# Two expert layers behind an attention stage: the second layer's logits made slot by slot in the first expert layer and carried in its rows

**Profiler page.** The page is one execution under the profiler, slowest core; times in us unless marked ns, Lnnn a source line. Parts: engine busy times, 40 slices in busy tenths (PEclk is TensorE's granted clock), DMA queues, the critical chain, the costliest instruction groups (busy, mean ns, idle before and its releaser), DMA issues. The chain is left out here.

```text
span 1040.4 us, 18088 instructions
## 1 busy us (share of the span) xinstructions
PE 889.1 (85%) x6192; PEld 725.4 (70%) x6193; DVE 277.9 (27%) x486; ACT 304.5 (29%) x488; POOL 288.6 (28%) x339
## 2 busy tenths in 40 slices
PE   1368999997993799999999999566599999999993
PEld 1157888786993577878778788343587877878772
DVE  5449579685637000000000000014400000000000
ACT  5667687783520111111111111021011111111110
POOL 7644645743001221212212122000211222212221
PEclk9569999998996899999999999878699999999997
DMA  9144473722227132414324413053141110101100
GB/s 279 24 121 99 116 177 73 171 54 46 54 55 257 37 118 74 154 37 148 117 70 156 147 60 140 11 176 129 32 149 32 38 38 30 44 30 38 38 30 22
DMA packets 116870, 94.21 MB, mean 91 GB/s; under 512 B 92332, under 2 KB 106708, under 8 KB 116816
## 3 DMA queue, kind: packets, MB, share of 16 engines
q1 hardware_dynamic: 109584, 72.42, 23.4%
q0 software_dynamic: 7232, 21.05, 6.3%
HBM read 79.29 MB, written 15.34 MB: 91 GB/s over the span
## 5 line engine op out<-in xcount | busy, mean ns | idle before, releaser
L1355 PE MATMUL e_ps_h<-e_x_t,all_w 128*128 128x128 f32 x2592 | 303.0, 278 | 0.0
L1355 PEld LDWEIGHTS e_ps_h<-e_x_t,all_w 128*128 128x128 f32 x2592 | 298.2, 194 | 0.8 <-issue 0.8
L1364 PE MATMUL e_ps_y<-all_w,e_h 128*128 128x384 f32 x864 | 287.6, 486 | 0.0
L1364 PEld LDWEIGHTS e_ps_y<-all_w,e_h 128*128 128x128 f32 x864 | 160.0, 190 | 100.1
L1328 DVE TENSOR_SCALAR e_y<-e_ps_y,all_gate 128x384 f32<-128x384 f32 x54 | 33.3, 617 | 574.7 <-PE e_ps_y L1364 574.7
L1315 ACT ACTIVATE e_h<-e_ps_h 128x512 f32<-128x512 f32 x108 | 64.5, 597 | 236.7 <-PE e_ps_h L1355 236.7
L1305 ACT COPY e_x_t<-e_ps_x 128x384 f32<-128x384 f32 x56 | 26.8, 479 | 310.4 <-PE e_ps_x L1343 310.4
L1284 POOL DMA_INDIRECT x_dram<-e_y,e_to x29 | 30.0, 1035 | 225.3 <-DVE e_y L1328 225.3
L1284 POOL DMA_INDIRECT out_dram<-e_y,e_to x25 | 25.9, 1036 | 192.0 <-DVE e_y L1328 192.0
L1270 POOL DMA_INDIRECT e_x<-x_dram,e_of x59 | 62.8, 1064 | 49.5 <-POOL e_of L1267 49.5
L722 PE MATMUL at_ps_s<-at_q_t,at_k_t 96*128 96x128 f32 x384 | 52.5, 282 | 6.8 <-DVE at_scores L599 5.5
(11 more groups left out here) (185 smaller groups left out, 935.5 us busy)
## 6 DMA issues: line engine op xcount, KB each, us to landing
all_w<-in_moe_w_dram SPq DMA_DIRECT2D x22, 1536.0 KB, 10.1
at_re<-in_a_re_dram SPq DMA_DIRECT2D x12, 384.0 KB, 3.8
at_im<-in_a_im_dram SPq DMA_DIRECT2D x12, 384.0 KB, 4.4
at_q<-in_q_dram SPq DMA_DIRECT2D x12, 384.0 KB, 4.9
at_k<-in_k_dram SPq DMA_DIRECT2D x12, 384.0 KB, 5.1
at_vb<-in_v_dram SPq DMA_DIRECT2D x24, 192.0 KB, 3.4
at_vs<-in_v_dram SPq DMA_DIRECT2D x48, 96.0 KB, 3.1
x_dram<-at_x SPq DMA_DIRECT2D x48, 96.0 KB, 2.2
```

Of the source, the lines that this page charges most:

```text
L1355: last = nc.tensor.matmul(ps_h[f // FB][:, f % FB * P:(f % FB + 1) * P], w1_sb[:, b, c, f * P:(f + 1) * P], x_t[:, j % 2, c], start=(c == ...
L1364: last = nc.tensor.matmul(ps_y[j % 2][:, 0:DO], h[:, f], w2_sb[:, b, f], start=(f == 0), stop=(f == FC - 1))
```

**Timings so far.**

| | before |
|---|---|
| median of 3 executions | 1042.6 us (1039.73 to 1045.14) |
| profiled execution, its own time | 1042.21 us |
| its span in the trace | 1040.4 us |
| granted TensorE clock, mean | 0.928 |
| TensorE (PE) busy | 889.1 us, 85% |
| VectorE (DVE) busy | 277.9 us, 27% |
| GpSimd (POOL) busy | 288.6 us, 28% |
| ScalarE (ACT) busy | 304.5 us, 29% |

**Computes.**

```python
N, D, E, F = 3072, 384, 8, 1024
# layer 1
logits = x @ w_gate                                  # [N, E]
e_idx = argmax(logits); gate_w = softmax(logits)[e_idx]
out[mask] = gate_w[mask, None] * (relu(x[mask] @ w1[e]) @ w2[e])
# layer 2, on that output
logits = x @ w_gate + modality_bias[modality_id]     # 2 modalities
...                                                  # the rest as in layer 1
```

**Patch.** In the first expert stage VectorE also makes the eight logits of each row of a slot: one multiplication of the 384 values with `w_gate_2` (broadcast to all partitions) into `terms` [128, 8, 384], and one sum over the last axis. They go into eight more columns of `y`, and the scatter writes rows of 392 values. The bias of every token by its modality is also made there. Route 2 loads only the eight logit columns and adds the bias. The final waits of both expert stages go from GpSimd to SyncE, which reads the counts at the start of the stage.

```diff
 # expert stage, VectorE, per slot (first expert stage only)
-                    nc.vector.tensor_scalar(y[:, j], ps_y[j % 2][:, 0:DO], table["gate"][:, bass.ds(n, 1)],
+                    nc.vector.tensor_scalar(y[:, j, 0:DO], ps_y[j % 2][:, 0:DO], table["gate"][:, bass.ds(n, 1)],
                                             None, ALU.mult).then_inc(y_ready, 1)
+                    if w_gate_next is not None:
+                        dve.wait_ge(y_ready, count(n, credit=2))
+                        nc.vector.tensor_tensor(terms[:], y[:, j, 0:DO].unsqueeze(1).to_broadcast([P, E, DO]),
+                                                wg[:].rearrange("p d e -> p e d"), ALU.mult).then_inc(terms_made, 1)
+                        dve.wait_ge(terms_made, count(n))
+                        nc.vector.tensor_reduce(y[:, j, DO:ROW_OUT], terms[:], AX_X, ALU.add)\
+                            .then_inc(logits_made, 1)
 # expert stage, GpSimd
-                    pool.wait_ge(y_ready, count(n, credit=2))
+                    if w_gate_next is None:
+                        pool.wait_ge(y_ready, count(n, credit=2))
+                    else:
+                        pool.wait_ge(logits_made, count(n))
...
-                for j in range(DEEP):
-                    for which, done in (("gathers", gathered[j]), ("scatters", scattered[j])):
-                        issued = pool.value_load(table[which][0:1, j:j + 1], min_val=16, max_val=16 * NSLOT)
-                        pool.wait_ge(done, issued)
-                        pool.sem_inc(waited, 1)
 # expert stage, SyncE
+                if w_gate_next is not None:
+                    sp.dma_start(wg[:].rearrange("p d e -> p (d e)"),
+                                 w_gate_next.rearrange("d e -> (d e)").unsqueeze(0).to_broadcast([P, DO * E]))\
+                        .then_inc(wg_loaded, 16)
...
+                ends = [[sp.value_load(table[which][0:1, j:j + 1], min_val=16, max_val=16 * NSLOT)
+                         for which in ("gathers", "scatters")] for j in range(DEEP)]
...
+                for j in range(DEEP):
+                    for done, issued in zip((gathered[j], scattered[j]), ends[j]):
+                        sp.wait_ge(done, issued)
+                        sp.sem_inc(granted, 1)
 # route 2, SyncE: the load of the rows, its turns, products and copies on all engines go
-                if made_logits is None:
-                    groups(sp, load)
+                if made_rows is not None:
+                    width = made_rows.shape[1]
+                    sp.dma_start(logit[:], made_rows[:, width - E:width].rearrange("(p t) e -> p t e", p=P))\
+                        .then_inc(logit_loaded, 16)
 # route 2, VectorE
-                    then(nc.vector.tensor_tensor(logit[:], logits_v, bias_of[:], ALU.add))
+                    dve.wait_ge(logit_loaded, 16)
+                    then(nc.vector.tensor_tensor(logit[:], logit[:], table["bias_of"][:], ALU.add))
```

More of the change, by code:

```diff
@@ L837, in _, with route_stage @@
                 turn_back(N - 1, 1)
[L840 to L848, removed]
+def route_stage(nc, logit, token, made_rows, table, const, prefix, prefetch=None):
+    NT, E = logit.shape[1], logit.shape[2]
     NSLOT = table["gate"].shape[1]
@@ L851, in route_stage @@
     SKIP = float(1 << 20)
[L852 to L855, removed]
     HOTS = 4
@@ L888, in route_stage @@
         used = t_.sb("used", [1, E])
+        free = t_.sb("free", [1, E + 2])
         total = t_.sb("total", [1, 1])
         total_i = t_.sb("total_i", [1, SLOTS_DEEP], I32)
-        free = t_.sb("free", [1, E + 2])
         ended = t_.sb("ended", [1, NSLOT, E])
         expert = t_.sb("expert", [1, NSLOT])
[L894 to L908, removed]
-        made = t_.sem("made")
[L910 to L914, removed]
+        ps_r, ps_c, ps_t = t_.ps("ps_r"), t_.ps("ps_c"), t_.ps("ps_t")
+        logit_loaded = t_.sem("logit_loaded")
+        made = t_.sem("made")
         chain = t_.sem("chain")
@@ L919, in route_stage @@
         ranked = t_.sem("ranked")
-        hot = t_.sem("hot")
         slotted = t_.sem("slotted")
         scaled = t_.sem("scaled")
-        granted = t_.sem("granted")
+        hot = t_.sem("hot")
         tabled = t_.sem("tabled")
-        def groups(eng, group):
-            with eng.Fori(0, TURNS - 1) as i:
-                for j in range(DEEP):
-                    group(i * DEEP + j, i, j, DEEP)
-            for j in range(DEEP):
-                group(NG - DEEP + j, TURNS - 1, j, DEEP - 1 - j)
         with nc.Block() as block:
@@ L974, in _ @@
             def _(pe):
[L975 to L1011, removed]
                 pe.wait_ge(chosen_ready, 1)
@@ L1029, in _ @@
             def _(act):
[L1030 to L1034, removed]
                 nc.scalar.preload_act_table_set("natural_log_exp_and_others")
-                if made_logits is None:
-                    act.sem_inc(t_copied, KC * DEEP)
-                    groups(act, copy_turned)
                 act.wait_ge(less_top, 1)
@@ L1053, in over_e @@
                     return t.unsqueeze(2).to_broadcast([P, NT, E])
-                logits_v = ps_l[:, 0:NT * E].rearrange("p (t e) -> p t e", e=E)
                 dve.wait_ge(made, 3)
[L1057 to L1072, removed]
-                    dve.sem_inc(lt_copied, DEEP)
-                    groups(dve, copy_logits)
-                    dve.wait_ge(turned_back, count(NG - 1, credit=DEEP))
-                if made_logits is None and bias is None:
-                    then(nc.vector.tensor_copy(logit[:], logits_v))
-                elif made_logits is None:
-                    then(nc.vector.tensor_tensor(logit[:], logits_v, bias_of[:], ALU.add))
+                if made_rows is not None:
+                    dve.wait_ge(logit_loaded, 16)
+                    then(nc.vector.tensor_tensor(logit[:], logit[:], table["bias_of"][:], ALU.add))
                 then(nc.vector.tensor_reduce(top[:], logit[:], AX_X, ALU.max))
@@ L1174, in load_expert, with expert_stage @@
         .then_inc(weights["loaded"][e % 2], 16)
-def expert_stage(nc, x_dram, w1, w2, out, table, const, prefix, weights, layer, next_expert=None):
-    N, DX = x_dram.shape
-    E, _, F = w1.shape
+def expert_stage(nc, x_dram, w1, w2, out, table, const, prefix, weights, layer, next_expert=None,
+                 w_gate_next=None, bias=None, modality=None):
+    N, ROW = x_dram.shape
+    E, DX, F = w1.shape
     DO = w2.shape[2]
+    ROW_OUT = out.shape[1]
     KC = DX // P
@@ L1201, in expert_stage @@
         to = t_.sb("to", [P, DEEP], I32)
-        x = t_.sb("x", [P, DEEP, DX])
+        x = t_.sb("x", [P, DEEP, ROW])
         x_t = t_.sb("x_t", [P, 2, KC, P])
         h = t_.sb("h", [P, FC, P])
-        y = t_.sb("y", [P, DEEP, DO])
+        y = t_.sb("y", [P, DEEP, ROW_OUT])
+        if w_gate_next is not None:
+            wg = t_.sb("wg", [P, DO, E])
+            terms = t_.sb("terms", [P, E, DO])
+            NM, NT = bias.shape[0], N // P
+            ids = t_.sb("ids", [P, NT, 2], I32)
+            is_m = t_.sb("is_m", [P, NT])
+            bias_sb = t_.sb("bias", [P, NM, E])
+            term = t_.sb("term", [P, NT, E])
         ps_x = [t_.ps(f"ps_x{j}") for j in range(2)]
@@ L1220, in expert_stage @@
         y_ready = t_.sem("y_ready")
+        wg_loaded = t_.sem("wg_loaded")
+        terms_made = t_.sem("terms_made")
+        bias_loaded = t_.sem("bias_loaded")
+        bias_made = t_.sem("bias_made")
+        logits_made = t_.sem("logits_made")
         def if_used(eng, n, i, j, more, slot):
@@ L1246, in wait_free @@
                     sp.sem_inc(granted, 1)
+                if w_gate_next is not None:
+                    sp.dma_start(wg[:].rearrange("p d e -> p (d e)"),
+                                 w_gate_next.rearrange("d e -> (d e)").unsqueeze(0).to_broadcast([P, DO * E]))\
+                        .then_inc(wg_loaded, 16)
+                    sp.dma_start(bias_sb[:].rearrange("p m e -> p (m e)"),
+                                 bias.rearrange("m e -> (m e)").unsqueeze(0).to_broadcast([P, NM * E]))\
+                        .then_inc(bias_loaded, 16)
+                    sp.dma_start(ids[:].rearrange("p t z -> p (t z)"),
+                                 modality.bitcast(I32).rearrange("(p n) -> p n", p=P)).then_inc(bias_loaded, 16)
+                ends = [[sp.value_load(table[which][0:1, j:j + 1], min_val=16, max_val=16 * NSLOT)
+                         for which in ("gathers", "scatters")] for j in range(DEEP)]
                 for e in range(2, E):
@@ L1327, in slot @@
                     dve.wait_ge(scattered[j], i * 16)
-                    nc.vector.tensor_scalar(y[:, j], ps_y[j % 2][:, 0:DO], table["gate"][:, bass.ds(n, 1)],
+                    nc.vector.tensor_scalar(y[:, j, 0:DO], ps_y[j % 2][:, 0:DO], table["gate"][:, bass.ds(n, 1)],
                                             None, ALU.mult).then_inc(y_ready, 1)
+                    if w_gate_next is not None:
```

(32 more changed lines are left out.)

**Outcome.** Faster: a run takes 2.7% less time than it did.

| | before | after |
|---|---|---|
| median | 1043.46 us (4 executions, 1039.73 to 1045.14) | 1014.87 us (4 executions, 1012.97 to 1017.73) |
| ratio | | 0.9734, 95% interval 0.9707 to 0.9761 |
| profiled execution, its own time | 1042.21 us | 1012.97 us |
| its span | 1040.4 us | 1011.3 us |
| granted TensorE clock, mean | 0.928 | 0.949 |

The account below looks back on a forecast made before the run. TensorE was taken to set layer 1's pace at 10.85 us per slot, with the work between layers wholly on the path. Saved 35 and 8, paid 9, 2 and 2: 30 in all, giving 1012 us, range 1001 to 1024.

Parts of the forecast that it names:

- Route 2's logits: Between the expert layers: 41.6 us of loading, turning and multiplying replaced by one load and one addition, 6 to 7 us; saves 35.
- The tail: After layer 1's last slot nothing hides VectorE's logit work, so the last scatter leaves 9 us later.
- The final waits: At the end of both expert layers, counts read early on SyncE save 4 us each, 8 together.
- The start of layer 1: The broadcast of 1.5 MB at the start of layer 1 may hold up the first gathers by 2 us.
- The slots: Layer 1's 29 slots: VectorE works 7 to 11 us of 10.85 each, mostly hidden, perhaps 2 us lost.
- The strongest way to slower: Strided multiplication over 8 us: VectorE needs about 12.2 us per slot, giving 1050 us; slower by over 0.5% had 0.03.

**Why the total was right, and one step of it wrong.**

The main cause of the measured outcome is that route 2 no longer loads, turns and multiplies the rows: the time from its first DMA issue to the addition that ends its logits fell from 41.57 to 3.78 us, and no product of either expert layer runs in that time. The smaller cause is that the eight final waits of each expert layer left GpSimd, about 12 us. Against these 50 us stand about 22 us of new costs in the first expert layer. 1012 us was forecast, with a range of 1001 to 1024, and 1014.87 us measured. Term by term:

- **Route 2's logits, 35 us saved.** Measured 37.8. The load of 3072 pieces of 32 bytes took 3.8 us up to the start of the addition, and 4.1 with it, and not 6 to 7.
- **The tail, 9 us paid.** Measured 9.1: the last scatter is issued 10.58 us after the last product instead of 1.49. The multiplication, forecast at 3.3 to 7 us, took 5.78. With the weights turned once, so that they are read contiguously, it took 3.36 us, which is what a contiguous read was forecast to cost; the stride of eight elements is the rest. The Trainium skill, "SBUF — State Buffer", section "Door 1: The DMA port swizzle (why `[64,N]` ≈ `[32,N]`)", says that SBUF is read in lines of 16 bytes and that a stride beyond four float32 values costs bandwidth; the stride of 32 bytes here agrees, with 5.78 us against 3.36.
- **The final waits, 8 us saved.** This term was too small. Moved alone, in the kernel before, they took the ratio to 0.9882 (0.9845 to 0.9919), 12 us. In both that kernel and the changed one the stretches from a layer's last scatter to its end fell by 5.3 and 5.5 us, 10.8 together, where 4 each was forecast.
- **The start of layer 1, 2 us paid.** The first product comes 2.0 us later after the stage's first gather copy (9.61 instead of 7.58 us), as was said, with the 1.5 MB of broadcast weights issued just before. In the kernel with only the final waits moved, which has no broadcast, the same stretch was 7.56 us. But that kernel also lacks the loads of the bias and the multiplication, so that the broadcast is the cause is argued and not shown.
- **The slots, "mostly hidden, with perhaps 2 us lost".** This step failed. The 29 slots took 327.43 us instead of 316.68, 10.75 us more. (Their first product took 7.12 us instead of 7.71, at a mean granted clock of 0.78 instead of 0.71 of full speed, so the loss in the other slots is 11.3.) The forecast compared VectorE's work with the length of a slot, 7 to 11 us against 10.85, and that held: 9.75. What it left out is GpSimd. While VectorE multiplied two operands that both lie in SBUF, GpSimd was blocked: its copy of 128 indices took 5.6 us instead of 0.2, or its gather issue 6.0 instead of 1.06. And the gather stood behind a scatter that now waits for the logits. For one slot the gather was issued 17.7 us ahead of its use before (364.28 to 382.01) and 3.3 us after (378.47 to 381.79), 9.2 of this by the wait for the logits and 5.4 by the block, while a gather needs 3.3 us in the median to land. With so little lead TensorE can wait wherever a gather takes longer, most plainly near a load of expert weights: from the turn at 381.79, just before the load issued at 381.91, to the next turn it is 13.13 us.

Two runs show that each half is needed. With the multiplication's rows read from PSUM, its duration (5.79 us) and the order unchanged, GpSimd's copy was back at 0.19 us and the slots at 317.21 us, the ratio 0.9612 against 0.9734. With the scatter issued before the logits are made and the block kept (the scatter's issue took 5.8 to 5.9 us in each slot), the slots took 317.13 us. A third way, the weights turned once so that the multiplication takes 3.36 us, shortened both and gave 317.18 us and the ratio 0.9579 (0.9545 to 0.9613). That is the lowest ratio, and this kernel also has the shorter tail, 8.26 us instead of 10.58; but its interval overlaps that of the reading from PSUM (0.9562 to 0.9662), so which of the two is faster stays open. And with eight slot buffers instead of four the slots took 10.85 us each outside the long gaps at each new pass of the loop, which made that kernel slower than the changed one as a whole (1027.68 us in one execution).

That the total came out nearly right is in part luck, because the errors cancel: the slots cost 8.8 us more than forecast, and route 2 and the waits brought 2.8 and 2.8 us more (10.8 by the stretches, against 8); the profiled executions also differ by 1.8 us in attention and route 1, which still do the same work. The strongest way to slower, a multiplication of over 8 us that makes VectorE need 12.2 us per slot, did not come. (Its sum is a little off: with 8 us VectorE would need 0.6 + 3.3 + 8 = 11.9 us, and 12.2 takes 8.3.)

The two parts of the change add up. With the waits left on GpSimd the logits part alone had the ratio 0.9854 (0.9811 to 0.9897), about 15 us; the waits alone had 0.9882, about 12; the whole has 0.9734, about 28.

**What to carry to other kernels.**

Work that is moved onto an idle engine is not free just because it fits in that engine's time: look also at which other engine it holds up, and at what stands behind it in order. Here GpSimd issues the gathers that feed TensorE, and a VectorE multiplication with two SBUF operands holds up what GpSimd does until it ends; one operand in PSUM, a shorter multiplication, or more lead for the gathers each removed the loss. For every DMA that feeds the bounding engine, write down its lead before and after, in microseconds, and compare it with the longest landing in the trace and not with the median.

**What the runs showed of the hardware that was not expected.**

- The issue of an indirect DMA on GpSimd, not only its copies, is held up while VectorE multiplies two SBUF operands: it took 6.03 us for a gather and 5.91 for a scatter instead of 1.04 to 1.06. It is not held up during a sum with one SBUF operand (3.35 us) nor during a multiplication with one tensor operand in PSUM and the other, with the gate, in SBUF (5.79 us): it took 1.06 us in both.
- 3072 pieces of 32 bytes, 96 KB in all, landed 3.7 us after issue, less than the 4.3 us of the 768 KB loads in rows of 1536 bytes in the kernel before (median of the first four).
- Eight register reads and waits on GpSimd at a stage's end cost 5.3 and 5.5 us more than the same on SyncE, read ahead of time.
- With a loop body of eight slots instead of four the first layer's slots took 15.9 us more at two new passes of the loop; the waits there name no engine or DMA, and the instruction queue moved 96 packets instead of 35.
